# Attention phases: the sum over earlier chunks moved from TensorE and GpSimd to VectorE

## The diff under test

TensorE forms the phases of every chunk by the triangular matrix alone. For a chunk that is not the first of its batch, VectorE subtracts in PSUM the last column of the chunk in front of it, which `sn` holds with its sign turned and with whole turns taken off (a new operation, `carry`); between the two units of a batch that column is kept in a small buffer (`keep_carry`). ScalarE's rounding waits for the carry. VectorE's subtraction of whole turns (`turn`), which stood first in its step, moves behind `turn_k` in the same step, and `carry` stands first in its place. GpSimd's sums of angles, their buffers and waits go.

```diff
--- before.py
+++ after.py
@@ -152,7 +152,7 @@
         assert second_at + 3 * ND <= top[0]
         half_way = top[0]
         a2_flat = cols(take(NW), NW)
-        th_sum = [cols(take(BANK), BANK) for _ in range(3)]
+        carried = cols(take(3 * BANK), HP).rearrange("p (g o) -> p g o", o=1)
         m2_f[0], w1_f[0], w2_f, sn_f[0], cs_f[0] = [cols(take(NW), NW) for _ in range(5)]
         q_m = [cols(take(BANK), BANK) for _ in range(2)]
         qt, kt = [[unit_cols(cols(take(NW), NW)) for _ in range(2)] for _ in range(2)]
@@ -286,7 +286,8 @@
         r_checked = sem("r_checked")
         sq_ratio = sem("sq_ratio")
         theta_done = sem("theta_done")
-        sums_done = sem("sums_done")
+        carry_done = sem("carry_done")
+        carry_kept = sem("carry_kept")
         a2t_done = sem("a2t_done")
         scan_done = sem("scan_done")
         ends_done = sem("ends_done")
@@ -450,6 +451,10 @@
 
             return max([j + 1 for j in range(i) if x_odd(j) == x_odd(i)], default=0)
 
+        def carries(k0):
+
+            return k0 - k0 // C
+
         def h_writes(i):
 
             return 16 * (i // HD + 1) + (16 * K * U // 2 if i % HD == 2 else 0)
@@ -757,26 +762,6 @@
                 pool.wait_ge(unit_e, m + 1)
                 nc.gpsimd.tensor_tensor(ratio_of(m)[0], raw_a(m)[1], ratio_of(m)[0], ALU.mult).then_inc(r0_done, 1)
 
-            def unit_th(i):
-                return th_flat[:, i * BANK:(i + 1) * BANK]
-
-            def first_sum(n):
-                pool.wait_ge(theta_done, n + 1)
-                if n:
-                    pool.wait_ge(phase_done, K * n)
-                    pool.wait_ge(sums_done, 2 * n)
-                before, i = (unit_th(1), 0) if n % 2 == 0 else (th_sum[1], 0)
-                nc.gpsimd.tensor_tensor(th_sum[0], before, unit_th(i), ALU.add).then_inc(sums_done, 1)
-
-            def second_sum(n):
-                pool.wait_ge(sums_done, 2 * n + 1)
-                at, i = (1, 2) if n % 2 == 0 else (2, 1)
-                nc.gpsimd.tensor_tensor(th_sum[at], th_sum[0], unit_th(i), ALU.add).then_inc(sums_done, 1)
-
-            def sum_angles(n):
-                first_sum(n)
-                second_sum(n)
-
             def root_prod(n, i):
                 if i == 0:
                     pool.wait_ge(inv_done, n + 1)
@@ -837,14 +822,8 @@
                 elif i == 0 and n < U:
                     for x in range(K):
                         root_prod(n, x)
-                    if n + 1 < U:
-                        first_sum(n + 1)
                 if k < K * U:
                     turn_q(n, i)
-                if k == 0:
-                    sum_angles(1)
-                if i == 0 and 0 < n < U - 1:
-                    second_sum(n + 1)
                 if i == 0 and k >= PICKED + 3 and (k - PICKED - 3) % C == 0:
                     scatter_rows((k - PICKED - 3) // C, K, C)
                 if i == 0 and p < U:
@@ -855,7 +834,6 @@
             add_squares(0)
             ratio_seed(0)
             route_consts()
-            sum_angles(0)
             add_squares(1)
             for k in range(0, K * U + 1):
                 step(k)
@@ -997,12 +975,13 @@
                 act.wait_ge(ratio_done, m + 1)
                 if m:
                     act.wait_ge(phase_done, K * m)
-                    act.wait_ge(sums_done, 2 * m)
                 S.activation(th[:, :, :, 0:D], dense(ratio_of(m)[1]), ACT.Arctan, scale=-1.0).then_inc(theta_done, 1)
 
             def whole_turns(n, i):
                 k0 = chunk_at(n, i)
                 act.wait_ge(phase_done, k0 + 1)
+                if k0 % C:
+                    act.wait_ge(carry_done, carries(k0))
                 if n >= 2:
                     act.wait_ge(qt_done, chunk_at(n - 2, i) + 1)
                     act.wait_ge(kt_done, chunk_at(n - 2, i) + 1)
@@ -1025,6 +1004,8 @@
 
             def turn_abs(n):
                 act.wait_ge(turn_done, K * (n + 1))
+                if n % 2 == 0:
+                    act.wait_ge(carry_kept, n // 2 + 1)
                 if n >= 2:
                     act.wait_ge(qt_done, K * (n - 1))
                     act.wait_ge(kt_done, K * (n - 1))
@@ -1375,6 +1356,31 @@
                 V.scalar_tensor_tensor(sn[n % 2][:, i], sn[n % 2][:, i], ROUND, by_pair(psum[:, phase_bank(n, i), :]), ALU.subtract, ALU.subtract
                                        ).then_inc(turn_done, 1)
 
+            def carry(n, i):
+                k0 = chunk_at(n, i)
+                if k0 % C == 0:
+                    return
+                dve.wait_ge(phase_done, k0 + 1)
+                last = sn[n % 2][:, i - 1, :, P - 1:P] if i else carried
+                if i:
+                    dve.wait_ge(turn_done, k0)
+                else:
+                    dve.wait_ge(carry_kept, n // 2 + 1)
+                phase = by_pair(psum[:, phase_bank(n, i), :])
+                V.tensor_tensor(phase, phase, last.to_broadcast([P, HP, P]), ALU.subtract).then_inc(carry_done, 1)
+
+            def finish_turn(a):
+                n, i = divmod(a, K)
+                turn(n, i)
+                if i == K - 1:
+                    if n % 2 == 0:
+                        keep_carry(n)
+                    ends(n)
+
+            def keep_carry(n):
+                dve.wait_ge(turn_done, K * (n + 1))
+                V.tensor_copy(carried, sn[n % 2][:, K - 1, :, P - 1:P]).then_inc(carry_kept, 1)
+
             def inverse(n):
                 dve.wait_ge(isq_done, 3 * n + 3)
                 V.tensor_tensor(w2_f, m2_f[n % 2], w2_f, ALU.mult).then_inc(inv_err, 1)
@@ -1538,9 +1544,7 @@
                 m, p = n + 1, n + 2
                 if k and prepared(k - 1):
                     a = prepared(k - 1)[-1]
-                    turn(*divmod(a, K))
-                    if a % K == K - 1:
-                        ends(a // K)
+                    carry(*divmod(a, K))
                 if i == 2 and k >= PICKED + 2 and (k - PICKED - 2) % C == 0:
                     weigh((k - PICKED - 2) // C)
                 if k == 2:
@@ -1559,11 +1563,14 @@
                 elif k < K * U:
                     weigh_inputs(n, i)
                     turn_k(n, i)
+                if k and prepared(k - 1):
+                    finish_turn(prepared(k - 1)[-1])
                 if k:
                     for a in prepared(k):
                         scan(*divmod(a, K))
                         if a != prepared(k)[-1]:
-                            turn(*divmod(a, K))
+                            carry(*divmod(a, K))
+                            finish_turn(a)
                 if i == 1 and k >= PICKED + 1 and (k - PICKED - 1) % C == 0:
                     place((k - PICKED - 1) // C)
                 if i == 0 and k >= PICKED and (k - PICKED) % C == 0:
@@ -1591,8 +1598,8 @@
                 scan(0, i)
             squares_second()
             for i in range(K):
-                turn(0, i)
-            ends(0)
+                carry(0, i)
+                finish_turn(i)
             fold_cols(0, m3t_early)
             fold_cols(1, m3t_early)
             inverse(0)
@@ -1847,24 +1854,13 @@
 
             def phases(n, i):
                 k0 = chunk_at(n, i)
-                before = None
-                if n % 2 == 0:
-                    before = (None, th_flat, th_sum[0])[i]
-                else:
-                    before = (th_sum[1], th_sum[0], th_sum[2])[i]
                 if i == 0:
                     pe.wait_ge(theta_done, n + 1)
-                if n % 2 == 0 and i == 2:
-                    pe.wait_ge(sums_done, 2 * n + 1)
-                if n % 2:
-                    pe.wait_ge(sums_done, 2 * n + i)
                 if n:
                     pe.wait_ge(turn_done, k0)
                 for g in range(HP):
                     at = psum[:, phase_bank(n, i), g * P:(g + 1) * P]
-                    last = mm(at, pair_rows(th, i, g), turn_sum, start=True, stop=before is None)
-                    if before is not None:
-                        last = mm(at, before[:, g * P:(g + 1) * P], turn_all, start=False, stop=True)
+                    last = mm(at, pair_rows(th, i, g), turn_sum, start=True, stop=True)
                 last.then_inc(phase_done, 1)
 
             def inputs_t(n, i):
```

## The computation

```python
mag = np.sqrt(a_re * a_re + a_im * a_im)
scale = np.minimum(mag, 0.999) / (mag + 1e-06)
a_re_n, a_im_n = (a_re * scale, a_im * scale)
for t in range(S):                       # S = 768, per batch (4) and head (8), D = 48
    new_re = ar * S_re - ai * S_im
    new_im = ar * S_im + ai * S_re
    kv = np.einsum('bhd,bhe->bhde', k[:, :, t], v[:, :, t])
    S_re, S_im = (new_re + kv, new_im)
    y[:, :, t] = np.einsum('bhd,bhde->bhe', q[:, :, t], S_re)
```

## The kernel as it stood

| | us |
|---|---|
| median of three runs | 919.98 |
| the profiled execution, its own time | 915.56 |
| its span in the profile | 913.8 |
| attention loop, from the trace | up to about 314 |
| TensorE busy over the span | 862.5 (94%) |
| VectorE, ScalarE, GpSimd busy | 487.9, 406.4, 418.7 |

### Its profile

One profiled execution on the slowest core, in us unless ns is written; L12 is line 12 of the kernel. 1 busy time (PEld: TensorE's weight loads), 2 busy tenths in 40 slices (PEclk: granted clock), 3 DMA queues, 4 the chain that ended last, 5 costly groups with the idle time before them and its releaser, 6 DMA issues.

```text
span 913.8 us, 17906 instructions
## 1 busy us (share of the span) xinstructions
PE 862.5 (94%) x6338; PEld 763.1 (84%) x6338; DVE 487.9 (53%) x816; ACT 406.4 (44%) x621; POOL 418.7 (46%) x266
## 2 busy tenths in 40 slices
PE   1879999989999998899999999999999999999997
PEld 1678988978988856799999999888989898888987
DVE  4978898988967453555455545623323141413220
ACT  5879899878865320333223322322223232312221
POOL 7556467576555369875778587430101000010101
PEclk9989999999999999999999999999999999999999
DMA  9814534634368268988988998752202020000000
GB/s 240 161 27 88 114 62 88 140 88 88 89 202 205 78 202 273 317 294 267 277 274 269 326 275 260 235 140 44 61 9 53 18 45 25 1 35 1 35 1 34
DMA packets 209305, 124.29 MB, mean 136 GB/s; under 512 B 168928, under 2 KB 195952, under 8 KB 208960
## 3 DMA queue, kind: packets, MB, share of 16 engines
q1 hardware_dynamic: 185968, 61.49, 29.7%
q0 software_dynamic: 10096, 36.23, 11.8%
q10 hardware_dynamic: 13152, 25.38, 7.6%
HBM read 88.00 MB, written 35.06 MB: 135 GB/s over the span
## 4 chain that ended last, share of the span: by engine, by line
PE 76%; DVE 6%; ACT 6%; POOL 5%; issue 5%; DMA 1%; SPq 0%; ACTq 0%; POOLq 0%; DVEq 0%
PE psum L2129 21%; PE psum L2114 14%; PE psum L2100 13%; PE psum L2152 11%; PE psum L2008 3%; PE psum L1936 3%; PE psum L482 3%; PE psum L1962 2%; PE psum L1954 1%; PE psum L1973 1%; PE psum L1919 1%; POOL arena L795 1%; DMA h_turned<-arena 1%; DVE arena L1338 1%; POOL arena L783 1%
## 5 line engine op out<-in xcount | busy, mean ns | idle before, releaser
L2129 PE MATMUL psum<-x2t,ring 128*128 128x512 f32 x864 | 197.7, 389 | 0.0
L2129 PEld LDWEIGHTS psum<-x2t,ring 128*128 128x128 f32 x864 | 162.0, 188 | 33.3
L961 POOL DMA_INDIRECT out_dram<-arena x24 | 23.2, 966 | 266.6 <-ACT arena L1316 259.7
L2114 PE MATMUL psum<-ring,f_ht 128*128 x744 | 135.0, 336 | 3.1 <-DVE f_ht L1760 2.8
L2114 PEld LDWEIGHTS psum<-ring,f_ht 128*128 128x128 f32 x744 | 130.4, 188 | 6.4 <-issue 4.2
L1815 DVE TENSOR_TENSOR ab_f<-psum,a_sb 128x512 f32<-128x512 f32 x48 | 33.1, 692 | 186.2 <-ACT a_sb L1306 186.1
L2152 PE MATMUL psum<-wfold_half,ab 128*128 128x384 f32 x576 | 101.0, 334 | 0.0
L2152 PEld LDWEIGHTS psum<-wfold_half,ab 128*128 128x128 f32 x576 | 100.2, 188 | 0.5
L1238 ACT ACTIVATE psum<-arena 128x512 f32<-128x512 f32 x62 | 34.8, 593 | 138.5 <-issue 82.6
L821 POOL TENSOR_TENSOR ring<-stage,ring 128x3072 fp32r<-128x3072 f32 x14 | 95.6, 6825 | 1.2
L1306 ACT COPY a_sb<-psum 128x512 f32<-128x512 f32 x48 | 28.1, 587 | 147.2 <-PE psum L2129 138.9
(11 more groups left out here) (190 smaller groups left out, 1487.7 us busy)
## 6 DMA issues: line engine op xcount, KB each, us to landing
stage<-in_moe_w_dram POOLq DMA_DIRECT2D x28, 768.0 KB, 8.0
h_turned<-arena ACTq DMA_DIRECT2D x31, 512.0 KB, 5.3
arena<-h_turned SPq DMA_DIRECT2D x124, 128.0 KB, 5.0
y_dense<-arena ACTq DMA_DIRECT2D x31, 194.0 KB, 5.1
arena<-x_by_expert SPq DMA_DIRECT2D x124, 48.0 KB, 5.1
arena<-in_a_re_dram SPq DMA_DIRECT2D x24, 192.0 KB, 3.9
arena<-in_a_im_dram SPq DMA_DIRECT2D x24, 192.0 KB, 3.8
arena<-in_q_dram SPq DMA_DIRECT2D x24, 192.0 KB, 3.0
```

The costliest lines, as they stand in the source:

```text
L2114: last = mm(psum[:, 5, 0:DM], f_ht[x][:, j, :], w2_ring[y][:, bass.ds(pr, 1), j * DM:(j + 1) * DM].rearrange("p o c -> p (o c)"), start=(j ...
L2129: last = mm(psum[:, bank, :], m_half[m][x][:, kc, j * P:(j + 1) * P], x2t[y][:, kc, :], start=(kc == 0 and x + y == 0), stop=(kc == KC - 1 ...
```

## Expected

Attention loop sets the change, no engine alone limiting; behind it TensorE limits, unchanged. Of 16 us saved, VectorE and ScalarE take 10, start 2, fullest VectorE 2: 920 - 2 = 918 us, 8 in 10 between 905 and 931.

## Timing with the edit

New time over old: 1.0193, so slower.

The changed kernel takes 936.27 us (929.65 to 938.81, four runs) against 917.35 us of the kernel before: a ratio of 1.0193, 95% interval 1.0149 to 1.0236. It is slower by about 19 us.

A forecast was written before the change was run, and what follows sets the result against it.

The forecast's parts named there:

- the strongest way to the slower side: Attention loop: ScalarE waits about 5 us for VectorE in each of six units, TensorE gains nothing; ends near 935 us.
- VectorE and ScalarE take 10 of the 16 us that TensorE gets back, and 2 more are lost where VectorE is fullest.: Steady attention loop: of TensorE's 16 us saved, VectorE and ScalarE take 10, and 2 go where VectorE is fullest.
- one place where ScalarE would wait, over 3 us: At 121.35 us in the loop, ScalarE's whole turns would wait over 3 us for the carry behind VectorE's earlier work.
- TensorE gets about 1 us back in 20 chunks, 16 us in the steady loop.: Chunks with a predecessor: without eight matmuls TensorE regains about 1 us each, at most 20 us, some 16 in steady loop.
- no engine alone is the limit in the loop: Attention loop before the change: TensorE busy 62.84 and ScalarE 59.15 of 65.20 us; next stretch, VectorE 63.11 of 69.90.
- VectorE goes to about 90 and 95%.: Two loop stretches: carries of 0.70 us, 14 us in all, raise VectorE from 84 and 90% busy to these shares.
- Four small copies: VectorE in the loop: four small copies added besides the 14 us of carries, with no time of their own in the sum.
- The start as a serial chain, 2 us.: Start of the loop: the three chunks of the first unit become a serial chain, put at 2 us.

## Looking back

### Why the prediction was wrong

It named the right mechanism and sized it wrong: the time, 936.27 us, lies above its range of 905 to 931 us. Nearest came what it gave as the strongest way to the slower side, five microseconds of waiting for ScalarE in each of six units, 30 us in all, ending near 935 us; ScalarE waited 31.2 us.

The main cause: ScalarE's rounding was made to wait for an operation of VectorE, the carry, that stands behind the last work of VectorE's step before, which is work on a whole unit of three chunks. ScalarE idled 31.2 us before its roundings, 1.3 us before the change. With that unit work and the carry swapped in VectorE's order, all else the same, ScalarE idled 9.1 us there, the kernel took 921.0 us, and the ratio to the kernel before fell from 1.0193 to 1.0025: 15 of the 19 us.

- *VectorE and ScalarE take 10 of the 16 us that TensorE gets back, and 2 more are lost where VectorE is fullest.* This is the step that failed. With 2 us for the start the prediction took 14 us off the 16. What went was 35 us, which makes the loss of 19. Some 12 us were not gained even with the carry left out (913.5 us, 4 us less than before). From there the carry ahead of the unit work cost 7.5 us (921.0 us), the start included, and the carry behind the unit work, as in the change, another 15.3 us (936.3 us). The prediction had seen one place where ScalarE would wait, over 3 us, but its 10 us were not worked out from a number of such places: 16 of the 24 roundings waited, 2 us on average. VectorE in turn waited longer for ScalarE's output in front of `unit_check`, the first part of that unit work: 6.7 us from 90 to 300 us, against 3.0 us before and nothing with the order swapped. That each loss feeds the next is argued from this, not shown by a run of its own.
- *TensorE gets about 1 us back in 20 chunks, 16 us in the steady loop.* The work went (a chunk's phase matmuls took 1.06 us in place of 1.95 us), but not all of it was time. With the carry left out the loop of the profiled execution ended 9.3 us earlier, and TensorE's wait for ScalarE's copies grew from 9.0 to 18.2 us. The prediction had said that no engine alone is the limit in the loop; here TensorE was 96% busy and ScalarE, at 91%, right behind.
- *VectorE goes to about 90 and 95%.* It was 83% busy in both stretches of the loop, where it had been 84 and 90%, because the loop grew with the wait. With the order swapped it was 90% busy from 90 to 300 us (85% in the kernel before), and the kernel was 15 us faster than the changed one. So the order cost more than the load. Added to the old kernel without any work, the wait for VectorE's unit work cost 7 us (924.3 against 917.6 us).
- *Four small copies* went into the sum for nothing. They took 5.5 us in all, 1.38 us on average, where the shortest took 0.17 us. Without them the ratio of the changed kernel was 1.0132 in place of 1.0193, with intervals that overlap and ScalarE's wait unchanged at 30.9 us; with the carry ahead of the unit work no cost of theirs showed (921.1 us without, 921.0 us with them).
- *The start as a serial chain, 2 us.* TensorE's first scores (its matmuls of k with q) began at 51.8 us after and 51.0 us before, but at 49.1 us with the carry left out: the chain cost 2.7 us, and other changes gave back 1.9 us.

What stays open is how much of the 15 us is TensorE's lower clock, which came with its waits and went with them. In the profiled executions the loop of the changed kernel ended 14.0 us later than with the order swapped, and up to there TensorE was busy 269.7 us against 261.5 us with the same matmuls. So some 8 of the 14 us stand as longer matmuls and 6 as idle time. How much faster the loop would have been at a full clock no run shows; the wait put alone into the old kernel made it 5.1 us late at a clock of 1.00.

### What to carry to other kernels

Here a new wait between two in-order engines cost what stands ahead of the awaited instruction in the other engine's order, far more than that instruction's own 0.69 us. Look there first, and move the awaited instruction ahead of work that nobody needs at once. In this loop, where engines 96, 91 and 84% busy feed one another, much of the work taken off the busiest turned into a wait for the next: by the prediction's estimate 16 us of matmuls went, and 4 us of time. A test that swaps two neighbours in one engine's order separates the price of the order from the price of the work.

### What the runs showed of the hardware

A copy of 4 columns on VectorE can take twelve times as long when GpSimd is at work on SBUF. In the changed kernel the copy took 0.17 us at 31.69 us, where GpSimd did nothing, and 2.13 us here, where it ended 0.04 us behind GpSimd's second multiplication:

```profile
255.54 1.29 POOL L779 TENSOR_TENSOR arena<-arena 128x512 f32<-128x512 f32 x1
...
255.96 2.13 DVE L1382 COPY arena<-arena 128x4 f32<-128x4 f32 x1
...
256.78 1.27 POOL L780 TENSOR_TENSOR arena<-arena 128x512 f32<-128x512 f32 x1
```

The Trainium skill, "SBUF — State Buffer", section "Who interferes with whom", says that VectorE's copies can use a pair of ports that GpSimd shares, and that the one that comes second is blocked until the other is done; this trace agrees, with 2.13 us for a copy that takes 0.17 us elsewhere. It adds that the copy waited past the end of the first multiplication (256.83 us) for the second, which had begun 0.05 us sooner.

TensorE ran at a lower clock after waits of 2.95 and 2.50 us. After the first, the one shown above, its granted clock from 126.60 to 131.30 us was 0.64 of full speed on average, a stretch partly at 1.2 and partly at 2.4 GHz, and the 32 score matmuls took 3.39 us against 2.06 us; after the second it was 0.64 from 161.20 to 166.00 us:

```profile
core 0: us, PE busy (x) PEld busy (x) DVE busy (x) ACT busy (x) POOL busy (x), PEclk, DMA share, GB/s
...
123.70:126.60 2.90, 0.00 (x0) 0.00 (x0) 0.51 (x2) 2.87 (x5) 2.62 (x1) 1.00 0.00 0
126.60:131.30 4.70, 4.70 (x41) 4.39 (x41) 1.77 (x3) 2.89 (x6) 2.63 (x1) 0.64 0.01 3
136.90:141.00 4.10, 4.10 (x75) 3.82 (x74) 4.07 (x6) 1.57 (x2) 0.00 (x0) 1.00 0.32 64
161.20:166.00 4.80, 4.74 (x44) 4.44 (x44) 3.03 (x9) 2.64 (x8) 2.10 (x1) 0.64 0.01 3
```

The Trainium skill, "TensorE: Matmul & The Clock Gate", section "What's actually happening", says that the clock of an idle TensorE falls to half and that work brings it back; this trace agrees, with 0.64 in the stretch behind the wait and 1.00 from 136.90 us. A short wait did not always cost clock: the kernel before waited 1.28 us at one place near 295 us and went on at 1.00, and with ScalarE's wait added the same place, 1.27 us long, was followed by 0.50 from 301.10 to 306.80 us.
